# Reordering the end of an attention stage on GpSimd, VectorE and ScalarE, ahead of a gated mixture of experts

## The chip, the core and the metric

The kernel runs on one core of one Trainium2 chip. Five engines work side by side, each on its own queue of instructions in the order in which the program gives them: TensorE (PE in the rows; PEld is its loading of weights), VectorE (DVE), ScalarE (ACT), GpSimd (POOL) and SyncE (SP, which here issues every DMA). They wait for each other on semaphores only. The metric is the device time of one execution in microseconds (us), as the median of several runs.

## The reference, cut to what matters

```python
scores = q @ k^T / sqrt(64)                      # 2 batches x 8 heads, 768 positions, head size 64
scores = where(sink or within the window of 128, scores, -1e9)
attn = softmax(scores) @ v                       # laid out as x: 1536 tokens x 512
logits = x @ w_gate; P = exp(logits - max)       # 8 experts
8 times: normalise P over experts, then over tokens
y = sum over e of P[:, e] * (relu(x @ w1[e]) @ w2[e])     # inner width 1024
out = ((y @ w_a) * (y @ w_b)) @ w_out            # inner width 1536
```

All of it is in float32 and must keep about that precision.

## The kernel before, in words

**Precision.** A float32 product is made of three passes: each operand is split into a high part (a rounded copy, written by ScalarE) and a low part (operand minus high part, written by VectorE or GpSimd). `three_pass` multiplies high by high, low by high, high by low. So every operand of a matmul needs a copy on ScalarE and then a subtraction on another engine. `xoh` and `xol` are the parts of the tokens, `wsh` and `wsl` those of the first weights, `w2h` and `w2l` those of the second. `x32` (the tokens before the split) and `xol` share one place in memory, so a low part may be written only when everything that reads the unsplit values is done.

**Fewer products.** The products with the first weights go by a scheme of seven products in place of eight (`P1` to `P7`), for which both operands need sums and differences of their blocks. `weight_sums` on GpSimd makes four sums of a half of the weights (`sub` 0 or 1); `ws_hi` (ScalarE) and `ws_lo` (VectorE) then split that half in three pieces, of 512, 512 and 768 columns; the second piece needs two of the four sums, the third all four. `w_lo` counts the low pieces, three to a half. `output_sum` and `output_sums` make three differences of the attention's outputs, `token_parts_hi` and `token_parts_lo` split them, and `outputs_hi` and `outputs_lo` split the outputs themselves.

**Attention** goes over eight pairs of heads, p = 0 to 7 (`PAIRS` is 8), in a software pipeline. In `pair(p)`, which every engine has, TensorE makes the scores of pair p + 2 in six tiles of queries, two at a time, and turns (transposes) the probabilities of pair p + 1 in three turns. VectorE masks each tile of scores and finds its extreme (`mask_scores`), ScalarE takes the exponentials (`exps`). Each turn is copied out of PSUM by ScalarE for the first head and VectorE for the second (`copy_turned`); the next turn uses the same bank, so it waits for these copies. Then TensorE weighs the values (`weigh`), spreads the reciprocals of the sums (`widen`), and VectorE scales the result (`scale_outputs`). In `weigh`, the part on the sink positions waits for ScalarE's third copy; `widen` waits until VectorE has masked all tiles of pair p + 2, since both use the same banks.

**The end of attention.** No scores are left for pairs 6 and 7 to run beside, and the first weights must be split before the experts start. TensorE goes on with `logits_of(0)` (20 matmuls of 384 columns), and then with the first `group` of expert products, P1, P5, P2, P6, P3, P7 of the first half of the weights (six matmuls each), then P1 of the second half and P4 of the first. P6 adds to the bank of P1, so it waits until ScalarE has copied P1 out (`keep`); P4 waits for three additions on VectorE (`add_product`). P1 of each half waits for the three low pieces of that half. In program order around the change:

- GpSimd: ..., `token_parts_lo(5)`, `weight_sums(0, 1)`, `outputs_lo(6)`, `outputs_lo(7)`, `token_parts_lo(7)`, `weight_sums(1, 0)`. The second half's sums use the same scratch tile as the first half's, so they wait for `w_lo` = 3.
- VectorE, `pair(6)`: scaling of pair 6, three copies of turns, `take_wide`, the three differences of pair 6, `token_parts_lo(6)`, all six low pieces of the weights. Then `pair(7)`: scaling of pair 7 and its differences, then `logits_out(0)` and the first group.
- ScalarE, `pair(6)`: three copies of turns with `outputs_hi(6)` between them, `token_parts_hi(6)`, `ws_hi` of the second half. Then `outputs_hi(7)`, `token_parts_hi(7)`, and the first group, which starts with `keep` of P1.

`outputs_lo(6)` is what raises `out_lo` to 7. It waits for the high parts and, because of the shared memory, for the three differences of its pair. TensorE starts on the logits with

```python
pe.wait_ge(s["x_ready"], 1)           # token_parts_lo(6), on VectorE
pe.wait_ge(s["out_lo"], PAIRS - 1)    # outputs_lo(6), on GpSimd
```

Of the kernel before, what the change touches and what calls it, by code (L numbers as in the profile page):

```python
# [33 lines left out]
def build(nc, qT, kT, v, sizes, w_gate, w1, w2, w_a, w_b, w_out, out):  # L34
# [23 lines left out]
    PAIRS = HEADS // 2  # L58
# [19 lines left out]
    with ctx:  # L78
        def sem(name):
            return ctx.enter_context(nc.semaphore(name))  # L80
# [94 lines left out]
        s = {n: sem(n) for n in names}  # L175
# [28 lines left out]
        def t_parts_before(p):  # L204

            return min(p, 2 * B) + 2 * max(p - 2 * B, 0)
# [203 lines left out]
        def _(pool):  # L410
# [91 lines left out]
            def token_parts_lo(p):  # L502

                i, b = divmod(p, B)
                k = i % 2
                pool.wait_ge(s["t_hi"], t_parts_before(p) + 1)
                if i < 2:
                    nc.gpsimd.tensor_tensor(xol[:, 4, k, b, :], x32[:, 5, k, b, :],
                                            xoh[:, 4, k, b, :].bitcast(F32), ALU.subtract).then_inc(s["t_lo"], 1)
                else:  # L510
                    nc.gpsimd.tensor_tensor(xol[:, 5:7, k, b, :], x32[:, 5:7, k, b, :],
                                            xoh[:, 5:7, k, b, :].bitcast(F32), ALU.subtract)
                    pool.wait_ge(s["t_hi"], t_parts_before(p) + 2)
                    ins = nc.gpsimd.tensor_tensor(xol[:, 2, k, b, :], x32[:, 2, k, b, :],
                                                  xoh[:, 2, k, b, :].bitcast(F32), ALU.subtract)
                    if p == PAIRS - 1:
                        ins.then_inc(s["x_ready"], 1)
# [28 lines left out]
            with pool.If(fits == 1):  # L546
                for p in range(B):
                    sink_columns(p)
                second_pair_lo()
                sink_columns(B)  # L550
                for p in range(B):
                    sink_probabilities(p)
                for p in range(PAIRS - 2):
                    if p + 3 < PAIRS:
                        sink_columns(p + 3)
                    output_sums(p)
                    outputs_lo(p)
                    sink_probabilities(p + 2)
                    if p == PAIRS - 4:
                        pool.wait_ge(s["qk_lo"], 2 * PAIRS)  # L560
                        weight_sums(0, 0)
                    token_parts_lo(p)
                weight_sums(0, 1)
                outputs_lo(PAIRS - 2)
                outputs_lo(PAIRS - 1)

            token_parts_lo(PAIRS - 1)
# [20 lines left out]
        def _(pe):  # L588
# [130 lines left out]
            def logits_of(pi):  # L719

                if pi == 0:
                    pe.wait_ge(s["x_ready"], 1)
                    pe.wait_ge(s["out_lo"], PAIRS - 1)
                    pe.wait_ge(s["gate_lo"], 1)
                else:
                    pe.wait_ge(s["out_lo"], PAIRS)
                for half, terms in enumerate((((0, 0), (1, 2)), ((0, 0), (4, 0), (3, 2)))):
                    parts = [(x, op, kc, k) for op, kc in terms for k in range(2) for x in (xoh, xol)]
                    for at, (x, op, kc, k) in enumerate(parts):
                        mm = nc.tensor.matmul(ps[:, L_BANK[pi][half], 0:HT], wgs[:, kc + k, :], x[:, op, k, pi, :],  # L730
                                              start=(at == 0), stop=(at == len(parts) - 1))
                    mm.then_inc(s["logits_t"], 1)
# [117 lines left out]

            def group(n, pi, opening=False, closing=False):
                for name in ("P1", "P5", "P2", "P6", "P3", "P7"):
                    if name == "P2" and isinstance(n, int):
                        if n == 0 and pi == 1:
                            pe.wait_ge(s["csum_part"], 5)
                        elif n == 1 and pi == 0:
                            pe.wait_ge(s["gate_now"], 1)
                    unit_product(name, n, 0, pi)
                unit_product("P1", n, 1, pi)
                unit_product("P4", n, 0, pi)  # L860
                if opening:
                    pe.wait_ge(s["lt_done"], 2)
                unit_product("P5", n, 1, pi)
                if isinstance(n, int) and n == 0 and pi == 1:
                    column_total(4)
                unit_product("P2", n, 1, pi)
                if opening:
                    logits_of(1)
                for name in ("P6", "P3", "P7"):
                    unit_product(name, n, 1, pi)  # L870
                if opening:
                    turn_logits()
                project(n, pi, 0, (0,))
                if opening:
                    pe.wait_ge(s["logits_in"], 1)
                if isinstance(n, int) and n == 0 and pi == 1:
                    column_total(5)
                project(n, pi, 1, (0,))
                unit_product("P4", n, 1, pi)
                if closing:  # L880
                    turn_sums(0)
                    turn_sums(1)
                project(n, pi, 0, (1,), total_in(n, pi, 0))
                if closing:
                    turn_sums(2)
                    turn_sums(3)
                project(n, pi, 1, (1,))
                for k in range(2, HTILES):
                    if closing:
                        turn_sums(2 * k)  # L890
                        turn_sums(2 * k + 1)
                    project(n, pi, k, (0, 1), total_in(n, pi, k))
# [119 lines left out]
        def _(act):  # L1012
# [77 lines left out]
            def pair(p):  # L1090
                for q in range(TURNS):
                    if p >= 0 and p + 1 < PAIRS:
                        copy_turned(p + 1, q)
                    if p >= 0 and q < 2:
                        outputs_hi(p, q == 1)
                    if p >= 0 and q == 2 and p + 3 < PAIRS:
                        split_pair_hi(p + 3)
                    if p + 2 < PAIRS:
                        exps(p + 2, (2 * q, 2 * q + 1))
                    if p == -1:  # L1100
                        copy_turned(p + 1, q)
                if p == -1:
                    split_pair_hi(B)
                if 0 <= p < PAIRS - 1:
                    token_parts_hi(p)
                if p == PAIRS - 3:
                    ws_hi(0, 0, (0, 1, 2))
                if p == PAIRS - 2:
                    act.wait_ge(s["scores"], 2 * QT * PAIRS)
                    ws_hi(0, 1, (0, 1, 2))  # L1110

# [175 lines left out]
        def _(dve):  # L1287
# [149 lines left out]
            def pair(p):  # L1437
                if 0 <= p < PAIRS - 1:
                    row_sums(p + 1)
                if p >= 0:  # L1440
                    scale_outputs(p, 0)
                for q in range(TURNS):
                    if p >= 0 and p + 1 < PAIRS:
                        copy_turned(p + 1, q)
                    if p >= 0 and q == 0:
                        if p < PAIRS - 1:
                            reciprocals(p + 1)
                        scale_outputs(p, 1)
                    if p == PAIRS - 1:
                        output_sum(p, q)  # L1450
                    if p + 2 < PAIRS:
                        if p >= -1 or q > 0:
                            mask_scores(p + 2, (2 * q, 2 * q + 1))
                    if p == -1:
                        copy_turned(p + 1, q)
                    if p == -1:
                        if q == 1:
                            row_sums(p + 1)
                        elif q == 2:
                            reciprocals(p + 1)  # L1460
                if 2 <= p + 3 < PAIRS:
                    queries_lo(p + 3)
                if -1 <= p < PAIRS - 1:
                    take_wide(p + 1)
                if 2 <= p + 3 < PAIRS:
                    keys_lo(p + 3)
                if p == PAIRS - 2:
                    for x in range(3):
                        output_sum(p, x)
                    token_parts_lo(p)  # L1470
                    ws_lo(0, 0, (0, 1, 2))
                    ws_lo(0, 1, (0, 1, 2))

            def logits_out(pi):
# [432 lines left out]
```

## Time and profile before

| what | value |
|---|---|
| median of 3 runs | 1425.8 us (1424.84 to 1426.03) |
| the profiled execution's own time | 1426.09 us |
| its span, first to last instruction | 1424.2 us |
| TensorE busy in the span | 1393.9 us, 98% |
| VectorE, ScalarE, GpSimd busy | 778.3, 494.1, 210.8 us |
| mean granted TensorE clock | 0.996 |

The span leaves out 1.9 us ahead of the first and behind the last instruction. Start times in the rows count from the start of the span. A row of the timeline is: start, duration, engine, line of the kernel, operation, what it writes and reads, shapes, how often (neighbours of one kind are merged, and then the duration is that of all of them); in brackets the idle time ahead of it and what ended that.

### The profile page before, as it was taken

How to read it: one execution, taken by the hardware profiler on the slowest of the kernel's cores; microseconds unless marked ns; L12 is line 12 of the kernel's file. 1: busy time of each engine (PE TensorE's matmuls, PEld its weight loads, DVE VectorE, ACT ScalarE, POOL GpSimd, SP SyncE). 2: the span in 40 equal slices, each digit the busy share in tenths (PEclk: the TensorE clock that was granted, in tenths of full speed). 3: DMA queues.
4: the chain of work that ended last, by engine and by line, in shares of the span. 5: the costliest groups of instructions: out<-in, count | busy, mean ns of one | idle time of the engine just before them, and what ended most of it. 6: DMA issues, size and time to landing. Idle time of an engine off the chain costs nothing.

```text
span 1424.2 us, 21088 instructions
## 1 busy us (share of the span) xinstructions
PE 1393.9 (98%) x7600; PEld 1252.8 (88%) x7600; DVE 778.3 (55%) x1497; ACT 494.1 (35%) x1073; POOL 210.8 (15%) x273
## 2 busy tenths in 40 slices
PE   6997999999999999999999999999999999999999
PEld 5776888889998888899988889998888999999998
DVE  7875674544545354454535445454544666656665
ACT  6883232222324222232423223232322443232331
POOL 3353010110101011010101101010111321101100
PEclk9998999999999999999999999999999999999999
DMA  5310000101000010100001010000100011101002
GB/s 177 102 58 31 31 30 30 60 27 34 30 29 29 29 59 15 44 29 29 29 29 59 15 44 29 29 29 29 60 16 30 15 34 42 32 28 45 30 1 89
DMA packets 51516, 56.65 MB, mean 40 GB/s; under 512 B 4352, under 2 KB 39168, under 8 KB 51456
## 3 DMA queue, kind: packets, MB, share of 16 engines
q1 hardware_dynamic: 51456, 55.87, 11.9%
q8 instruction: 36, 0.59, 0.2%
q14 instruction: 24, 0.20, 0.0%
HBM read 52.71 MB, written 3.15 MB: 39 GB/s over the span
## 4 chain that ended last, share of the span: by engine, by line
PE 95%; DVE 1%; ACT 1%; issue 1%; DMA 0%; POOL 0%; SPq 0%; DVEq 0%
PE ps L704 30%; PE ps L706 30%; PE ps L705 30%; PE ps L628 1%; PE ps L666 1%; PE ps L607 1%; ACT pr L1056 1%; PE ps L643 1%; PE ps L730 1%; PE ps L775 1%; DMA rq<-in_q_dram 0%; PE ps L676 0%; DVE acc L1821 0%; ACT pt L1063 0%; DVE pr L1366 0%
## 5 line engine op out<-in xcount | busy, mean ns | idle before, releaser
L704 PE MATMUL ps<-xoh,wsh 128*128 128x384 f32 x1232 | 413.5, 336 | 0.0
L706 PE MATMUL ps<-xol,wsh 128*128 128x384 f32 x1232 | 412.5, 335 | 0.0
L705 PE MATMUL ps<-xoh,wsl 128*128 128x384 f32 x1232 | 412.1, 335 | 0.0
L704 PE MATMUL ps<-w2h,hh 128*128 128x512 f32 x912 | 360.5, 395 | 0.0
L706 PE MATMUL ps<-w2l,hh 128*128 128x512 f32 x912 | 359.8, 395 | 0.0
L705 PE MATMUL ps<-w2h,hl 128*128 128x512 f32 x912 | 359.6, 394 | 0.0
L1668 DVE SCALAR_TENSOR_TENSOR acc<-ps,g_now,acc 128x512 f32<-128x512 f32 x180 | 135.1, 751 | 201.7 <-PE ps L706 201.7
L704 PEld LDWEIGHTS ps<-xoh,wsh 128*128 128x128 f32 x1232 | 231.3, 188 | 3.8
L705 PEld LDWEIGHTS ps<-xoh,wsl 128*128 128x128 f32 x1232 | 231.3, 188 | 3.7
L706 PEld LDWEIGHTS ps<-xol,wsh 128*128 128x128 f32 x1232 | 231.2, 188 | 0.0
L706 PEld LDWEIGHTS ps<-w2l,hh 128*128 128x128 f32 x912 | 171.7, 188 | 39.8
L704 PEld LDWEIGHTS ps<-w2h,hh 128*128 128x128 f32 x912 | 171.9, 188 | 35.9
L705 PEld LDWEIGHTS ps<-w2h,hl 128*128 128x128 f32 x912 | 171.8, 188 | 35.7
L468 POOL TENSOR_TENSOR sst<-raw 128x256 f32<-128x256 f32 x44 | 32.8, 745 | 1037.9 <-DVE wsl L1433 1037.9
L1162 ACT COPY st<-ps 128x384 f32<-128x384 f32 x96 | 46.1, 480 | 375.8 <-PE ps L706 375.8
L1641 DVE TENSOR_TENSOR st<-ps,st 128x384 f32<-128x384 f32 x96 | 53.5, 558 | 125.6 <-PE ps L706 125.6
L1641 DVE TENSOR_TENSOR ab<-ps,ab 128x384 f32<-128x384 f32 x96 | 53.5, 558 | 81.8 <-PE ps L706 81.7
L1649 DVE SCALAR_TENSOR_TENSOR hl<-ps,hh 128x384 fp32r<-128x384 f32 x64 | 35.7, 557 | 77.5 <-ACT hh L1175 76.9
L1037 ACT CAST wsh<-raw 128x512 fp32r<-128x512 f32 x88 | 52.0, 621 | 61.5 <-POOL raw L470 61.5
L1433 DVE TENSOR_TENSOR wsl<-raw,wsh 128x512 fp32r<-128x512 f32 x88 | 61.1, 709 | 17.0 <-ACT wsh L1037 17.0
L1175 ACT ACTIVATE hh<-ps 128x384 fp32r<-128x384 f32 x64 | 31.5, 491 | 106.1 <-PE ps L706 106.1
L1162 ACT COPY ab<-ps 128x384 f32<-128x384 f32 x96 | 46.1, 480 | 55.8 <-PE ps L706 55.8
(153 smaller groups left out, 1295.5 us busy)
## 6 DMA issues: line engine op xcount, KB each, us to landing
raw<-in_w_dram SPq DMA_DIRECT2D x32, 512.0 KB, 3.4
raw<-in_w_dram SPq DMA_DIRECT2D x16, 1024.0 KB, 5.4
rk<-in_k_dram SPq DMA_DIRECT2D x8, 384.0 KB, 3.8
rq<-in_q_dram SPq DMA_DIRECT2D x8, 384.0 KB, 4.5
vs<-in_v_dram SPq DMA_DIRECT2D x8, 384.0 KB, 4.2
raw<-in_w_a_dram SPq DMA_DIRECT2D x6, 512.0 KB, 3.4
raw<-in_w_b_dram SPq DMA_DIRECT2D x6, 512.0 KB, 3.6
raw<-in_w_out_dram SPq DMA_DIRECT2D x6, 512.0 KB, 3.6
```

The source lines that it names most:

```text
L468: nc.gpsimd.tensor_tensor(s1, a21, a22, ALU.add).then_inc(s["s_sum"], 1)
L607: mm = nc.tensor.matmul(ps[:, bank + a, 0:width[j]], q[rows, queries], kk[rows, keys], start=(x == 0), stop=(x == 2))
L704: nc.tensor.matmul(o, ah, bh, start=first, stop=False, skip_group_check=True)
L705: nc.tensor.matmul(o, al, bh, start=False, stop=False, skip_group_check=True)
L706: return nc.tensor.matmul(o, ah, bl, start=False, stop=last, skip_group_check=True)
L1037: nc.scalar.copy(ws_piece(wsh, sub, j), ws_raw(sub, j)).then_inc(s["w_hi"], 1)
L1162: nc.scalar.copy((st, ab)[sub][:, slot, :], ps[:, bank_of(sub, name), 0:HT]).then_inc(s["kept"], 1)
L1175: nc.scalar.activation(hh[:, 2 * sub + 1, 0, :], ps[:, bank_of(sub, "P4"), 0:HT], ACT.Relu)\
L1433: nc.vector.tensor_tensor(ws_piece(wsl, sub, j), ws_raw(sub, j), ws_piece(wsh, sub, j).bitcast(F32), ALU.subtract)\
L1641: nc.vector.tensor_tensor(t, ps[:, bank_of(sub, name), 0:HT], t, ALU.add).then_inc(s["c_add"], 1)
L1649: nc.vector.scalar_tensor_tensor(out=hl[:, 2 * sub + m, half, :], in0=src, scalar=0.0, in1=hh[:, 2 * sub + m, half, :].bitcast(F32), op0=A ...
L1668: ins = nc.vector.scalar_tensor_tensor(out=acc[:, tile, :], in0=ps[:, Y_BANK + k % 2, :], scalar=g_now[:, tile:tile + 1], in1=acc[:, tile, ...
```

## The change

GpSimd takes the low parts of the outputs of pair 6 ahead of the second half's weight sums. VectorE makes the first low piece of the first half of the weights before its copies of the turns of pair 7, the three differences of pair 6 between its second and third copy, and the other two pieces after `take_wide`; the low parts of pair 6's differences, the differences of pair 7 and the second half's pieces come after the scaling of pair 7. ScalarE splits the second half of the weights after the outputs of pair 7 instead of before. TensorE waits for the low parts of pair 6's differences (`x_ready`) ahead of P6 of the first group instead of ahead of the logits, which don't read them. And in every `pair(p)` with p from 0 to 5, ScalarE makes its second copy of a turn after the exponentials of one tile instead of two, and three tiles' exponentials follow it.

```diff
@@ GpSimd
                     token_parts_lo(p)
+                outputs_lo(PAIRS - 2)
                 weight_sums(0, 1)
-                outputs_lo(PAIRS - 2)
                 outputs_lo(PAIRS - 1)
@@ TensorE, logits_of
                 if pi == 0:
-                    pe.wait_ge(s["x_ready"], 1)
                     pe.wait_ge(s["out_lo"], PAIRS - 1)
                     pe.wait_ge(s["gate_lo"], 1)
@@ TensorE, group
                 for name in ("P1", "P5", "P2", "P6", "P3", "P7"):
+                    if name == "P6" and opening:
+                        pe.wait_ge(s["x_ready"], 1)
@@ ScalarE, pair
                     if p + 2 < PAIRS:
-                        exps(p + 2, (2 * q, 2 * q + 1))
+                        exps(p + 2, (2 * q, 2 * q + 1) if p < 0 else ((0,), (1, 2, 3), (4, 5))[q])
...
-                if p == PAIRS - 2:
+                if p == PAIRS - 1:
                     act.wait_ge(s["scores"], 2 * QT * PAIRS)
                     ws_hi(0, 1, (0, 1, 2))
@@ VectorE, pair
                 if p >= 0:
                     scale_outputs(p, 0)
+                if p == PAIRS - 2:
+                    ws_lo(0, 0, (0,))
                 for q in range(TURNS):
                     if p >= 0 and p + 1 < PAIRS:
                         copy_turned(p + 1, q)
+                    if p == PAIRS - 2 and q == 1:
+                        for x in range(3):
+                            output_sum(p, x)
                     if p >= 0 and q == 0:
                         if p < PAIRS - 1:
                             reciprocals(p + 1)
                         scale_outputs(p, 1)
-                    if p == PAIRS - 1:
-                        output_sum(p, q)
...
                 if p == PAIRS - 2:
+                    ws_lo(0, 0, (1, 2))
+                if p == PAIRS - 1:
+                    token_parts_lo(p - 1)
                     for x in range(3):
                         output_sum(p, x)
-                    token_parts_lo(p)
-                    ws_lo(0, 0, (0, 1, 2))
                     ws_lo(0, 1, (0, 1, 2))
```

## Rows read from the trace of the kernel before

**Rows 1.** Who TensorE waited for over the span: total, times, longest.
```profile
PE ps L730 <- issue: 10.3, 1, 10.3
...
PE ps L628 <- ACT pt L1063: 4.9, 6, 0.8
```

**Rows 2.** Busy time by engine in stretches: PE, PEld, DVE, ACT, POOL, then the granted clock.
```profile
112.00:114.00 2.00, 0.00 (x0) 0.00 (x0) 1.83 (x3) 0.00 (x0) 0.62 (x1) 1.00 0.00 0
114.00:116.00 2.00, 0.00 (x0) 0.00 (x0) 0.10 (x1) 0.62 (x1) 1.84 (x4) 0.61 0.78 240
126.00:1424.00 1298.00, 1294.17 (x6564) 1171.82 (x6562) 685.83 (x1197) 404.80 (x807) 156.38 (x194) 1.00 0.10 34
```

**Rows 3.** TensorE's timeline from the last weighing to P4 of the first group.
```profile
108.90 0.82 PE L676 MATMUL ps<-pt,vz 128*64 128x128 f32 x12
119.98 0.66 PE L730 MATMUL ps<-xoh,wgs 128*128 128x384 f32 x1 [10.26 <-issue]
...
125.69 0.33 PE L704 MATMUL ps<-xoh,wsh 128*128 128x384 f32 x1
...
132.97 0.33 PE L704 MATMUL ps<-xoh,wsh 128*128 128x384 f32 x1
```

**Rows 4.** GpSimd's timeline there: low parts, the first weight sum, pair 6's low parts.
```profile
100.97 1.84 POOL L511 TENSOR_TENSOR xol<-x,xoh 128x768 fp32r<-128x768 f32 x1
...
113.38 1.04 POOL L468 TENSOR_TENSOR sst<-raw 128x256 f32<-128x256 f32 x1 [9.62 <-DVE wsl L1433]
...
117.14 0.99 POOL L481 TENSOR_TENSOR xol<-x,xoh 128x384 fp32r<-128x384 f32 x1
118.09 1.79 POOL L484 TENSOR_TENSOR xol<-x,xoh 128x384 fp32r<-128x384 f32 x1
```

**Rows 5.** VectorE's timeline there: copies of turns, differences, low pieces of the weights.
```profile
102.99 0.69 DVE L1386 COPY pt<-ps 128x512 f32<-128x512 f32 x1 [1.66 <-PE ps L676]
...
106.35 0.56 DVE L1386 COPY pt<-ps 128x384 f32<-128x384 f32 x1 [1.53 <-PE ps L628]
...
107.69 0.55 DVE L1412 TENSOR_TENSOR x<-x 128x384 f32<-128x384 f32 x1
...
111.08 1.29 DVE L1433 TENSOR_TENSOR wsl<-raw,wsh 128x512 fp32r<-128x512 f32 x2
112.28 0.95 DVE L1433 TENSOR_TENSOR wsl<-sst,wsh 128x768 fp32r<-128x768 f32 x1
```

**Rows 6.** ScalarE's timeline there: high pieces of the weights, the last differences.
```profile
100.88 1.14 ACT L1037 CAST wsh<-raw 128x512 fp32r<-128x512 f32 x2
...
115.25 0.62 ACT L1037 CAST wsh<-raw 128x512 fp32r<-128x512 f32 x1 [4.62 <-POOL raw L470]
...
121.18 0.83 ACT L1086 CAST xoh<-x 128x768 fp32r<-128x768 f32 x1 [0.68 <-DVE x L1415]
```

**Rows 7.** GpSimd and VectorE side by side in the last stage, on SBUF operands.
```profile
1196.34 0.74 POOL L468 TENSOR_TENSOR sst<-raw 128x256 f32<-128x256 f32 x1 [19.86 <-DVE wsl L1433]
1197.16 1.07 POOL L470 TENSOR_TENSOR raw<-raw 128x256 f32<-128x256 f32 x1
1198.19 1.19 POOL L471 TENSOR_TENSOR sst<-sst,raw 128x256 f32<-128x256 f32 x1
...
1196.71 2.06 DVE L1808 TENSOR_TENSOR w2l<-raw,w2h 128x512 fp32r<-128x512 f32 x2
```

**Rows 8.** The third copy of a turn and what follows it, pairs 1 and 4.
```profile
48.23 0.56 DVE L1386 COPY pt<-ps 128x384 f32<-128x384 f32 x1 [0.49 <-PE ps L628]
...
49.09 0.56 ACT L1063 COPY pt<-ps 128x512 f32<-128x512 f32 x1
...
50.20 0.39 PE L676 MATMUL ps<-pt,vz 128*64 128x128 f32 x4
...
85.30 0.57 ACT L1063 COPY pt<-ps 128x512 f32<-128x512 f32 x1
...
86.02 0.39 PE L676 MATMUL ps<-pt,vz 128*64 128x128 f32 x4
```

## The prediction

> **What bounds the kernel now.** I read the busy times by stretch first. From 126 us on TensorE is busy 1294.2 of 1298.0 us at a granted clock of 1.00 [rows 2], and the change touches nothing there; so any gain lies in the first 126 us. The view of who TensorE waited for names two waits that the change could reach [rows 1]: one of 10.3 us ahead of the first logits (L730), and six that add up to 4.9 us, at most 0.8 us each, ahead of a turn (L628), for ScalarE's copy (L1063).
>
> The first wait is read in four timelines. TensorE ends the last weighing at 108.90 + 0.82 = 109.72 us and starts the logits at 119.98 [rows 3]. The row blames no engine, so I looked for what ends just before 119.98. It is GpSimd's second low part of pair 6: 118.09 + 1.79 = 119.88 [rows 4]. That is the `out_lo` wait. It is late because the weight sums of the second half stand ahead of it in GpSimd's queue, and these had waited until 113.38 for VectorE's low pieces [rows 4], which VectorE made between 111.08 and 113.23 [rows 5]. So the chain is VectorE's low pieces, four sums, two low parts.
>
> The gap costs more than itself. The granted clock is 1.00 for some time into it and then falls (0.61 as the mean of 114 to 116 us) [rows 2]: to the lower of the two levels, 1.2 instead of 2.4 GHz. The 20 logits matmuls then take 125.69 - 119.98 = 5.71 us. At the full clock, 42 matmuls of the same 384 columns take 132.97 - 125.69 = 7.28 us [rows 3], 0.173 us each, so 20 would take 3.47 us. The slow clock costs 2.24 us.
>
> **The end of attention, step by step.** I keep the clock of the trace and take off what the loop gains at the end.
>
> *VectorE's early piece.* ScalarE writes the first two high pieces from 100.88 to 102.0 [rows 6], so the low piece can start near 101.5, in the 1.66 us that VectorE idles ahead of its copy at 102.99 [rows 5]. It would fit, but GpSimd then runs an instruction from 100.97 to 102.81 [rows 4], and rows 7 show that such neighbours take turns. There VectorE's two subtractions take 2.06 us, where two of that shape take 1.29 [rows 5]; GpSimd's sums take 1.07 and 1.19 instead of 0.74; and the times fit if whoever comes second waits until about 0.15 us before the other's end. So the piece runs from 102.7 to 103.3 and the copies behind it, the reciprocals and `widen` are 0.3 us late. Cost 0.3 us.
>
> *The differences of pair 6.* Three at 0.55 [rows 5] are 1.65 us, in the 1.53 us that VectorE idles ahead of its third copy at 106.35 [rows 5]: 0.1 us over, which TensorE does not see, since it weighs the first half meanwhile. They end by 106.7.
>
> *The low parts of pair 6.* Nothing else is ahead of them on GpSimd: 2 x 1.0 us [rows 4], 106.8 to 108.8. That is before the weighing ends, now at 110.0. So the logits start at 110.0 at the full clock, end at 113.5, and without another wait P6 would start at 116.6 (three products of 1.04 us) and P4 at 120.8. Before, P4 started at 132.97 [rows 3]. The bound of this part is 132.97 - 120.8 = 12.2 us: 10.26 of gap less the 0.3, and 2.24 of clock.
>
> *What is late next.* GpSimd's weight sums now run while VectorE has its own SBUF work, and ScalarE's queue holds `token_parts_hi(7)` and `keep` of P1 behind `ws_hi`, which waits for those sums. VectorE's second and third pieces wait for the low part that GpSimd is running (until 108.6) and end by 110.1; only then may the sums start. VectorE scales pair 7 from PSUM until 111.0 and has five SBUF subtractions (0.95 + 4 x 0.55 = 3.15 us [rows 5]) against four sums of 0.74 [rows 7]. Taking turns, the second sum ends at 112.5, the fourth at 114.4, the last difference at 115.3. ScalarE makes the second high piece (0.62) by 113.1 and the third (0.83) by 115.3, then the differences' high parts (0.83 and about 0.4) [rows 6], and keeps P1 by 116.9. P6 waits 0.3 us for that. VectorE's three pieces of the second half (0.69, 0.69, 0.95) then meet the two low parts of pair 7 (1.0 each): the last ends at 118.95, `w_lo` = 6, 1.1 us before P1 of the second half wants it. Behind it on VectorE come two copies of logits and the addition for P2 (0.55 each), a 512-column piece of the second weights that must wait for GpSimd's 1.84 us low part, and the additions for P3 and P7. These end at 122.1 where P4 could have started at 120.8. P4 waits 1.4 us in all, the 0.3 included.
>
> The bounds of this unseen wait: nothing, if the two engines did not meet, and about 5 us, if each of the eleven meetings between 108 and 121 us cost a whole sum less the overlap (0.74 - 0.15 = 0.6 each, 6.5) with the slack of 1.3 taken off. I take 1.4, because the turns of rows 7 are the same operations of the same sizes. This end then gives 12.2 - 1.4 = 10.8 us.
>
> The Trainium skill, "SBUF — State Buffer", section "Who interferes with whom", says that a VectorE instruction with two SBUF inputs and a GpSimd instruction that reads SBUF share a port pair, that whoever starts first keeps it for the whole instruction, and that the other blocks. It speaks against the new order, which puts both engines' SBUF work into the same microseconds. The trace agrees, with 1.07 and 1.19 for sums that take 0.74 [rows 7] and 1.79 for a low part that takes 0.99 [rows 4]. By the rule the sum is the one above; without it this part would be 12.5 us.
>
> *The moved waits.* `x_ready` comes with VectorE's low parts at about 112.9, P6 starts at 116.6 or later: hidden by logits and three products. If that cover were gone it would cost 2.9 us. The two loads that SP issues on `w_lo` = 3 and 6 serve the next step of the experts, two whole groups of products later: hidden.
>
> **The loop, step by step.** With the second copy one tile (two exponentials) earlier, the wait of 0.82 us ahead of the third turn goes in all six pairs. But TensorE then meets ScalarE's third copy, which has the same work ahead of it as before. In pair 1 that copy ends at 49.09 + 0.56 = 49.65, where TensorE used it at 50.20 [rows 8]: it can come 0.5 us earlier, not 0.8. VectorE's masks, the other condition for `widen`, come forward by the 0.49 us for which it idled ahead of its third copy [rows 8], so they allow the same. Pairs 0 to 3 are alike: 4 x 0.5 = 2.0 us. In pairs 4 and 5 ScalarE has one cast more ahead of its third copy: it ends at 85.30 + 0.57 = 85.87, used at 86.02 [rows 8]: 0.1 each at best. Sum 2.1 us. Bounds: nothing, and 4.9 if the whole wait went [rows 1]; I take 2.1, because the rows of the third copy hold it there. The exponentials that now come behind the copy are read by TensorE only in the next turn, several us later.
>
> **Sum.** 10.8 + 2.1 = 12.9. The profiled execution took 1426.09 us (span 1424.2 and 1.9 around it), which gives 1413.2; the median of the runs is 0.3 lower, so I predict 1412.9 us. A difference of 0.2% (2.9 us) is about what a measurement of this kernel can tell from no change.
>
> **The rivals.**
>
> *The engines don't get in each other's way.* If their instructions interleave without loss, no piece is late, P4 starts unhindered, and the gain is 12.5 + 2.1 = 14.6: 1411.2. Against it stand rows 7; for it, that much of VectorE's work there reads PSUM.
>
> *The loop gains nothing.* Something else than the copies holds the pace of a pair, for instance VectorE's masks behind its third copy: 10.8 alone, 1415.0. For it: 0.1 us of slack in pairs 4 and 5; against it the 0.5 in four pairs.
>
> *The queue of ScalarE or VectorE is later than I make it.* If the turn-taking costs 2 us more than the 1.4 (a long low part of GpSimd that gets in ahead at the wrong moment, 1.84 us), P4 starts at 124.2: 1414.9; at the bound of 5 us, 1416.5.
>
> *Slower.* ScalarE now waits for GpSimd's fourth sum with `keep` of P1 queued behind it, and P6 waits for that. Each us by which the sum is late past 114.1 goes straight to the end. It turns into a loss only if the sum comes later than about 127.5, 13 us after my estimate, and into one that can be measured at about 130.5. Four sums and the two low parts ahead of them are 5 us of work, so nothing in the rows makes such a wait: it would take an `out_lo` or `w_lo` that comes much later than read here.
>
> *No change.* The logits wait for something that I have not seen and that also ends near 119.9, such as the load of the gate's weights. The low part that ends 0.10 us before the start makes this unlikely: 1424 to 1426 us.
>
> **How the numbers follow.** My forecast 0.53, no interference 0.17, no gain in the loop 0.13, later queues 0.12, no change 0.03, slower 0.02. All of the first four gain more than 2.9 us: faster 0.95, same 0.03, slower 0.02. The range goes from just under the best case, 1411.2, to the bound of the later queues with part of the loop's gain lost, 1416.5; the two ends leave out about one in ten, the last two cases and a little more.
>
> **What would show it.** In the profile after, the wait ahead of L730 is gone or under 1 us, the clock stays at 1.00, and the logits take 3.5 us. The six waits of L628 on L1063 are gone, with waits of L676 on L1063 in their place, and pairs 0 to 3 are 0.5 us shorter, 4 and 5 by 0.1. TensorE waits about 1 to 2 us in P6 or P4 for ScalarE's copy of P1 or VectorE's additions, and GpSimd's sums between 110 and 115 us are stretched. The prediction is wrong if the logits still wait, if the clock falls, or if a wait of several us stands between P2 and P4.

## The result and the profile after

The median fell from 1425.55 us (1424.84 to 1426.03, 4 runs) to 1412.78 us (1412.62 to 1413.0, 4 runs): a ratio of 0.9911, with a 95% interval of 0.9894 to 0.9928, and 12.77 us gained. Forecast were 1412.9 us and 12.9. The profiled execution took 1412.62 us, its span is 1410.8, and the mean granted clock rose from 0.996 to 1.000.

Who TensorE waited for, in the kernel after (engine, line, for whom; us in total, times, longest), answers to [rows 1]:

```profile
PE ps L607 <- DVE wsl L1356: 9.8, 1, 9.8
PE ps L628 <- ACT pt L1064: 1.3, 2, 0.8
PE ps L676 <- ACT pt L1064: 1.2, 3, 0.5
...
PE ps L704 <- DVE st L1646: 0.9, 1, 0.9
PE ps L643 <- DVE esum L1380: 0.5, 1, 0.5
PE ps L704 <- ACT st L1163: 0.3, 1, 0.3
```

The wait of 10.3 us ahead of the logits is gone; no row is left for their line, now L729. The first row stands at the start of the kernel, in code that the change doesn't touch. The two waits of L628 that are left (at 20.57 and 23.08 us) lie in `pair(-1)`, which the change leaves as it was, so the six of the loop are gone. In the last three rows are the new waits at `widen`, P6 and P4, 1.7 us together.

TensorE's timeline of the kernel after (start, duration, engine, line, operation, in brackets the wait and its releaser) answers to [rows 3] and [rows 8]:

```profile
46.99 1.30 PE L666 MATMUL ps<-pt,vs 128*64 128x256 f32 x12
48.34 0.44 PE L676 MATMUL ps<-pt,vz 128*64 128x128 f32 x4
...
82.91 0.44 PE L676 MATMUL ps<-pt,vz 128*64 128x128 f32 x4 [0.46 <-ACT pt L1064]
...
101.09 1.53 PE L643 MATMUL ps<-ident,esum 128*64 128x128 f32 x24 [0.47 <-DVE esum L1380]
...
106.12 0.82 PE L676 MATMUL ps<-pt,vz 128*64 128x128 f32 x12
106.87 0.44 PE L729 MATMUL ps<-xoh,wgs 128*128 128x384 f32 x1
...
110.45 0.33 PE L704 MATMUL ps<-xoh,wsh 128*128 128x384 f32 x1
...
114.05 0.41 PE L704 MATMUL ps<-xoh,wsh 128*128 128x384 f32 x1 [0.32 <-ACT st L1163]
...
119.35 0.44 PE L704 MATMUL ps<-xoh,wsh 128*128 128x384 f32 x1 [0.90 <-DVE st L1646]
```

The logits start at 106.87, right behind the weighing (106.12 + 0.82 = 106.94), and take 110.45 - 106.87 = 3.58 us in place of 5.71. P6 starts at 114.05, P4 at 119.35.

With the starts of pairs 0 and 6 from the same view (31.19 and 102.81 before, 30.39 and 99.52 after), the 13.4 us between the two spans split up:

| stretch | before | after | gained |
|---|---|---|---|
| start of the span to pair 0 | 31.19 | 30.39 | 0.80 |
| pairs 0 to 5 | 71.62 | 69.13 | 2.49 |
| start of pair 6 to P4 | 30.16 | 19.83 | 10.33 |
| behind P4 | 1291.23 | 1291.45 | -0.22 |

The 0.80 is not put down to the change: the code ahead of pair 0 is the same, and over all the kernels below, with one trace each, the start of pair 0 varies between 30.4 and 31.1 us. Without it, 12.6 us are left, near the 12.77 of the medians.

The stretches of [rows 2] in the kernel after (busy time of PE, PEld, DVE, ACT, POOL, then the granted clock):

```profile
110.00:112.00 2.00, 2.00 (x13) 2.00 (x12) 1.97 (x3) 0.59 (x2) 1.44 (x2) 1.00 0.04 14
112.00:114.00 2.00, 1.73 (x10) 1.41 (x9) 2.00 (x3) 2.00 (x5) 1.46 (x2) 1.00 0.03 8
114.00:116.00 2.00, 1.95 (x11) 1.98 (x12) 2.00 (x2) 1.81 (x4) 2.00 (x2) 1.00 0.02 4
```

The clock stays at 1.00. VectorE, which had 0.10 us of work between 114 and 116 us before, is now busy all the time, beside GpSimd. What that does is seen in the two timelines. VectorE in the kernel after, which answers to [rows 5]:

```profile
98.39 1.91 DVE L1434 TENSOR_TENSOR wsl<-raw,wsh 128x512 fp32r<-128x512 f32 x1 [0.17 <-ACT wsh L1038]
...
108.82 1.09 DVE L1428 TENSOR_TENSOR xol<-x,xoh 128x384 fp32r<-128x384 f32 x1
109.83 1.09 DVE L1413 TENSOR_TENSOR x<-x 128x384 f32<-128x384 f32 x1
...
112.32 2.10 DVE L1434 TENSOR_TENSOR wsl<-raw,wsh 128x512 fp32r<-128x512 f32 x2
114.35 1.77 DVE L1434 TENSOR_TENSOR wsl<-sst,wsh 128x768 fp32r<-128x768 f32 x1
...
118.29 1.01 DVE L1646 TENSOR_TENSOR st<-ps,st 128x384 f32<-128x384 f32 x2
```

GpSimd in the kernel after, which answers to [rows 4]:

```profile
97.92 1.83 POOL L511 TENSOR_TENSOR xol<-x,xoh 128x768 fp32r<-128x768 f32 x1
...
103.71 1.01 POOL L481 TENSOR_TENSOR xol<-x,xoh 128x384 fp32r<-128x384 f32 x1 [2.55 <-DVE x L1418]
104.67 1.01 POOL L484 TENSOR_TENSOR xol<-x,xoh 128x384 fp32r<-128x384 f32 x1
107.24 0.74 POOL L468 TENSOR_TENSOR sst<-raw 128x256 f32<-128x256 f32 x1 [1.56 <-DVE wsl L1434]
108.06 1.43 POOL L470 TENSOR_TENSOR raw<-raw 128x256 f32<-128x256 f32 x1
...
110.58 0.94 POOL L473 TENSOR_TENSOR sst<-raw,sst 128x256 f32<-128x256 f32 x1
112.54 1.33 POOL L481 TENSOR_TENSOR xol<-x,xoh 128x384 fp32r<-128x384 f32 x1 [1.02 <-DVE x L1418]
113.84 1.46 POOL L484 TENSOR_TENSOR xol<-x,xoh 128x384 fp32r<-128x384 f32 x1
```

The low parts of pair 6 end at 105.68, 1.2 us ahead of the logits. The early piece (98.39) takes 1.91 us and ends only 0.55 us behind GpSimd's row that started before it; alone a piece takes 0.69. The reciprocals that `widen` (L643) waits for stand behind it on VectorE. The two pieces of the second half take 2.10 where two took 1.29, the third 1.77 instead of 0.95 [rows 5], and GpSimd's low parts beside them 1.33 and 1.46 instead of 1.0.

### The profile page after: what moved, and what is told of

It is laid out like the page before. It is cut to its first block, busy times and chain, and to the rows that moved or that the text cites. A ratio compares the mean times of both kernels' runs of the same rounds, so it can differ in the third digit from the quotient of the medians.

```text
span 1410.8 us, 21089 instructions
## 1 busy us (share of the span) xinstructions
PE 1391.1 (99%) x7600; PEld 1248.3 (88%) x7600; DVE 783.4 (56%) x1497; ACT 494.0 (35%) x1073; POOL 212.8 (15%) x273
## 4 chain that ended last, share of the span: by engine, by line
PE 95%; ACT 2%; DVE 2%; issue 0%; POOL 0%; DMA 0%; SPq 0%; DVEq 0%; ACTq 0%; POOLq 0%
PE ps L704 30%; PE ps L706 30%; PE ps L705 30%; ACT pr L1057 2%; PE ps L666 1%; PE ps L628 1%; PE ps L607 1%; PE ps L774 1%; PE ps L643 1%; PE ps L676 1%; DMA rq<-in_q_dram 0%; ACT pt L1064 0%; DVE acc L1826 0%; PE ps L729 0%; DVE wsl L1434 0%
```

## The experiments

Each group of runs had the kernel before beside it, with medians of 1425.49 (e1 to e4), 1425.21 (e5 to e8) and 1425.72 us (e9, e10). The gain is the difference to that median; the change as it is gained 12.77. Of e5 to e10, whose differences from the change are near a microsecond, the traces say more than the medians.

| run | median us (range) | ratio, 95% interval | gain us |
|---|---|---|---|
| e1, the loop alone | 1423.31 (1422.6 to 1423.64) | 0.9984 [0.9975, 0.9994] | 2.2 |
| e2, the end alone | 1415.13 (1414.78 to 1415.36) | 0.9928 [0.9911, 0.9944] | 10.4 |
| e3, sums first | 1419.5 (1418.94 to 1422.01) | 0.9962 [0.9947, 0.9976] | 6.0 |
| e4, `x_ready` early | 1414.56 (1413.92 to 1415.15) | 0.9926 [0.9909, 0.9942] | 10.9 |
| e5, last low parts later | 1411.74 (1411.48 to 1412.1) | 0.9905 [0.989, 0.9921] | 13.5 |
| e6, first piece late | 1412.76 (1412.41 to 1413.44) | 0.9913 [0.99, 0.9927] | 12.4 |
| e7, ScalarE's cast later | 1412.81 (1412.35 to 1413.21) | 0.9913 [0.9899, 0.9926] | 12.4 |
| e8, high pieces early | 1413.43 (1413.02 to 1413.87) | 0.9917 [0.9903, 0.993] | 11.8 |
| e9, e5 to e7 together | 1411.29 (1411.09 to 1411.88) | 0.9901 [0.9884, 0.9918] | 14.4 |
| e10, e9 and a fourth | 1411.34 (1411.1 to 1411.64) | 0.99 [0.9883, 0.9916] | 14.4 |

**e1 and e2** split the change. e1 is the kernel before with only this line; e2 is the kernel after with it put back:

```
- exps(p + 2, (2 * q, 2 * q + 1))
+ exps(p + 2, (2 * q, 2 * q + 1) if p < 0 else ((0,), (1, 2, 3), (4, 5))[q])
```

> The kernel before with ScalarE's second copy of a turn moved alone. My theory: TensorE's wait moves from the third turn to ScalarE's third copy, pairs 0 to 3 are about 0.5 us shorter and 4 and 5 about 0.1: 2.1 to 2.5 us less than before, near 1423.3, with the wait ahead of the logits as it was (10.3 us). Rival, the whole 4.9 us of the six waits goes: near 1420.7. Rival, nothing is gained, since something else holds the pace of a pair: 1425.6. [...]

> The changed kernel with ScalarE's second copy put back behind two tiles. My theory: the two parts add up, so this is the changed kernel plus 2.1 to 2.5 us: near 1415.1, with the logits starting as the last weighing ends and the waits at P6 and P4 of the first group as in the changed kernel (0.3 and 0.9 us). Rival, the end of attention needed the earlier copies to be in time: later than 1416.5.

Both came as expected. The two gains, 2.2 and 10.4, add up to 12.5 of the 12.77 when they are taken unrounded, so within the noise the parts neither help nor hinder each other. In e1 the wait ahead of the logits stands as before:

```profile
117.01 0.66 PE L730 MATMUL ps<-xoh,wgs 128*128 128x384 f32 x1 [10.27 <-issue]
```

All that the loop gains is thus passed on to the end, and the logits start as much earlier as TensorE comes to them. In e2 the six waits of the loop are back (L628 for ScalarE's copy: 5.4 us, 7 times, the one of `pair(-1)` among them) and the waits at P6 and P4 are the 0.3 and 0.9 us of the change. One trace shows that the parts do meet a little: `widen` waits 0.25 us in e2, 0.47 in the change.

```profile
103.81 1.53 PE L643 MATMUL ps<-ident,esum 128*64 128x128 f32 x24 [0.25 <-DVE esum L1380]
```

**e3** is the kernel after with GpSimd's two calls in their old order; all else of the new order stays.

```
- outputs_lo(PAIRS - 2)
  weight_sums(0, 1)
+ outputs_lo(PAIRS - 2)
```

> The changed kernel with only GpSimd's two lines put back: the weight sums of the second half ahead of the low parts of pair 6. My theory, that this order is what held the logits: they wait again, for four sums that start at 107.2 us and two low parts behind them, stretched by VectorE's work, to about 114, a gap of 7 us; the waits at P6 and P4 (1.5 us) go, and the clock falls or not at the end of the gap: 1417.5 to 1420.5. Rival, that VectorE's and ScalarE's new orders alone free TensorE: under 1414.

Of the 12.8 us, 6.8 are lost again. TensorE's timeline of e3 names the reason:

```profile
113.67 0.69 PE L729 MATMUL ps<-xoh,wgs 128*128 128x384 f32 x1 [6.18 <-POOL xol L484]
```

And the stretches of e3 (columns as above) show the clock:

```profile
110.00:112.00 2.00, 0.00 (x0) 0.00 (x0) 1.97 (x3) 0.83 (x1) 1.92 (x3) 1.00 0.02 8
112.00:114.00 2.00, 0.33 (x1) 0.33 (x2) 2.00 (x3) 0.83 (x1) 1.61 (x2) 0.55 0.03 8
114.00:116.00 2.00, 2.00 (x7) 2.00 (x7) 2.00 (x4) 0.51 (x1) 1.83 (x2) 0.50 0.01 4
```

The low parts come behind the four sums again, and all the rest of the new order takes only 4 of the 10 us off the wait. TensorE is idle for 6.2 us, the granted clock falls to the lower level, and the logits take 119.69 - 113.67 = 6.02 us. In return there are no waits at P6 and P4: TensorE comes later than the copies and additions that it would have waited for. So 6.2 of wait and 2.4 of clock, less the 1.6 that these waits cost the change, are 7.0, near the 6.8 measured. GpSimd's order is what the larger part of the gain hangs on. No run exchanges these two calls alone in the kernel before: that the gain needs this order is shown, that the order by itself would bring it is not.

**e4** is the kernel after with the wait for `x_ready` back ahead of the logits (and no longer ahead of P6).

```
  def logits_of(pi):
      if pi == 0:
+         pe.wait_ge(s["x_ready"], 1)
```

> The changed kernel with only the wait for the low parts of pair 6's differences put back ahead of the logits. My theory: those come at 109.9 us, so the logits start 3.0 us later than in the changed kernel, and the waits at P6 and P4, 1.5 us, go because their engines get that time: 1.5 us more, near 1414.3; the granted clock stays at 1.00 over a gap of 3 us. Rival, the moved wait is worth its whole 3 us: 1415.8. Rival, it is worth nothing: 1412.8.

It costs 1.8 us. TensorE's timeline of e4:

```profile
110.04 0.44 PE L730 MATMUL ps<-xoh,wgs 128*128 128x384 f32 x1 [3.00 <-DVE xol L1427]
```

The wait is 3.0 us, near the 2.9 that the prediction gave for the cover of the moved wait. It costs less than it lasts, since P6 and P4 no longer wait: 3.0 - 1.6 = 1.4. The traced execution, the fastest of the four, bears that out: from the start of pair 0 to P4 it takes 120.90 - 30.48 = 90.42 us, where the change takes 88.96. What the rest of the 1.8 is stays open. The granted clock was 1.00 throughout this gap in the traced execution.

**e5** lets GpSimd start the low parts of pair 7 only when VectorE has made its three pieces of the second half.

```
  weight_sums(0, 1)
+ pool.wait_ge(s["w_lo"], 6)
  outputs_lo(PAIRS - 1)
```

> The changed kernel with one wait more on GpSimd: the low parts of pair 7 start only when VectorE's three low pieces of the second half of the weights are done. My theory, that these two engines' turn-taking makes the wait at P4: the pieces take 2.2 us instead of 3.8, VectorE's additions are in time, the wait of 0.9 us (1.06 with its restart) goes, and the low parts still come ahead of the second logits: 1.0 us less, near 1411.8. Rival, VectorE's queue is simply too long there: no change, 1412.8. Rival, the low parts are then late for the second logits: later than 1413.

VectorE's timeline of e5 shows the pieces without a neighbour, at their own durations:

```profile
112.70 1.28 DVE L1435 TENSOR_TENSOR wsl<-raw,wsh 128x512 fp32r<-128x512 f32 x2
113.90 0.95 DVE L1435 TENSOR_TENSOR wsl<-sst,wsh 128x768 fp32r<-128x768 f32 x1
```

In the view of who TensorE waited for in e5, P4's row is gone, and only P6's is left for this line:

```profile
PE ps L705 <- ACT st L1164: 0.3, 1, 0.3
```

From P1 to P4 it now takes 118.77 - 110.83 = 7.94 us, where the change takes 119.35 - 110.45 = 8.90: 1.0 us less, of which the medians show 0.7 to 1.0. GpSimd's low parts started at 114.93 rather than 112.54 us, and no wait of TensorE names them. So VectorE's turns with GpSimd are what made P4 wait. The additions are now just in time: they end at 117.71 + 1.01 = 118.72, 0.05 us ahead of P4.

**e6** takes away the early piece, whose place is held by a wait, and makes all three behind `take_wide`.

```
- ws_lo(0, 0, (0,))
+ dve.wait_ge(s["w_hi"], 1)
...
- ws_lo(0, 0, (1, 2))
+ ws_lo(0, 0, (0, 1, 2))
```

> The changed kernel with VectorE's first low piece back behind the copy of the reciprocals (the wait for its high piece stays where it was). The wait of 0.5 us ahead of the spreading of the reciprocals goes, since the piece no longer has to take turns with GpSimd's 1.84 us instruction, but the third piece ends at the same time as in the changed kernel (107.1 us), so the sums and all behind them are where they were. My theory: TensorE comes 0.5 us earlier to P6 and P4 and waits there 0.5 us longer: no change, 1412.8. Rival, the early piece costs its 0.5 us: 1412.3. Rival, it had bought time for the sums: 1413.3.

No difference, as expected. `widen`'s wait of 0.47 us is gone, and P6's has grown by 0.59, from 0.32 to 0.91 (TensorE's timeline of e6):

```profile
114.85 0.41 PE L704 MATMUL ps<-xoh,wsh 128*128 128x384 f32 x1 [0.91 <-ACT st L1163]
...
120.15 0.44 PE L704 MATMUL ps<-xoh,wsh 128*128 128x384 f32 x1 [0.89 <-DVE st L1646]
```

VectorE's third piece ends 7.71 us behind the start of pair 6 (107.90 - 100.19), 7.58 in the change. So the sums, ScalarE's third piece and `keep` of P1 behind it come 0.1 us later than in the change, and TensorE, which comes 0.46 earlier, waits for them at P6. P4's wait, behind that one, is as it was.

**e7** moves ScalarE's second cast of the outputs in pairs 4 and 5 behind its third copy, to take away what the prediction had named as the bound there.

```
- if p >= 0 and q < 2:
-     outputs_hi(p, q == 1)
+ if p >= 0 and q == 0:
+     outputs_hi(p, False)
+ if p >= 0 and q == (2 if 4 <= p < PAIRS - 2 else 1):
+     outputs_hi(p, True)
```

> The changed kernel with ScalarE's second cast of outputs behind the third copy of a turn in pairs 4 and 5. My theory, that in these pairs ScalarE's third copy is what TensorE waits for and this cast is the 0.4 us that sets them apart from pairs 0 to 3: 0.4 us less in each, near 1412.0, both pairs at 11.4 us. Rival, GpSimd, which is busy all through pair 5, gets its low parts later and hands the loss on: 1412.8 or more.

This missed: 1412.81 where 1412.0 was expected, and the rival, that GpSimd hands the loss on, came in. Its mechanism in the loop held. Pairs 4 and 5 became as short as pairs 0 to 3: pair 4 goes from 76.34 to 87.72 us, 11.38 instead of 11.80. It is given back in pair 6 (TensorE's timeline of e7):

```profile
101.54 1.53 PE L643 MATMUL ps<-ident,esum 128*64 128x128 f32 x24 [1.33 <-DVE esum L1382]
```

GpSimd's timeline of e7 shows why:

```profile
83.35 1.00 POOL L481 TENSOR_TENSOR xol<-x,xoh 128x384 fp32r<-128x384 f32 x1 [2.44 <-ACT xoh L1076]
...
98.37 1.83 POOL L511 TENSOR_TENSOR xol<-x,xoh 128x768 fp32r<-128x768 f32 x1
```

The late cast delays GpSimd's first low part (83.35 instead of 80.65), and from 87 us on GpSimd has hardly any idle time to make that good. Its long low part ends at 100.20, which is 1.09 us behind the start of pair 6 at 99.11; in the change it ends at 99.75, 0.23 us behind 99.52. VectorE's early piece waits for it, and `widen` for VectorE: 0.86 us more, just the growth of the wait from 0.47 to 1.33.

**e8** puts ScalarE's high pieces of the second half back ahead of the outputs of pair 7.

```
- if p == PAIRS - 1:
+ if p == PAIRS - 2:
      act.wait_ge(s["scores"], 2 * QT * PAIRS)
      ws_hi(0, 1, (0, 1, 2))
```

> The changed kernel with ScalarE's split of the second half of the weights back ahead of the outputs of pair 7. ScalarE then keeps P1 about 1.0 us later, after the third piece, two casts of outputs and two of differences, so P6 waits 1.3 instead of 0.3 us. My theory: P4's wait for VectorE, which doesn't depend on it, takes that up, and nothing changes, 1412.8 to 1413.1. Rival, the 1.0 us comes on top: 1413.8.

It lies between the two expectations: 0.6 to 1.0 us above the change by the medians, 0.6 by the traces (start of pair 0 to P4: 89.57 us against 88.96). TensorE's timeline of e8:

```profile
115.62 0.41 PE L704 MATMUL ps<-xoh,wsh 128*128 128x384 f32 x1 [1.14 <-ACT st L1163]
...
120.69 0.44 PE L704 MATMUL ps<-xoh,wsh 128*128 128x384 f32 x1 [0.67 <-DVE st L1646]
```

P6 waits 0.8 us longer, because ScalarE stands waiting for the sums with the casts of pair 7 behind it, and P4 only 0.2 us less, for VectorE's piece of the second weights, ahead of the last additions, took 2.27 us there beside GpSimd's long low part (0.93 in the change).

**e9** joins the edits of e5, e6 and e7: e6's takes away the early piece that spoiled e7, and e5's the wait at P4 that e6 and e7 kept.

> The changed kernel with three of the edits above together: VectorE's first low piece back behind the copy of the reciprocals, ScalarE's second cast of outputs behind the third copy in pairs 4 and 5, and GpSimd's low parts of pair 7 behind VectorE's pieces. My theory, that the cast's 0.8 us in the loop was lost only because the early piece waits for GpSimd: with that piece gone no wait stands ahead of the spreading of the reciprocals (it was 1.3 us with the cast moved alone), so the last weighing ends 1.3 us earlier than in the changed kernel, P6 waits 0.5 us longer for ScalarE, P4 hardly waits: 1.8 us less, near 1411.0. Rival, the end of attention is held by GpSimd and takes all of it back but the 1.0 of the low parts: 1411.8.

It takes 1411.29 us, 1.5 us below the change by the medians, and 1.7 against the kernel before of its own group: the fastest that ran here, with e10 level. That is nearer to the 1411.0 expected than to the rival's 1411.8. All pairs take 11.38 us; from the start of pair 0 to the logits it takes 75.17 us (105.71 - 30.54) instead of 76.48, the 1.3 us expected; no wait is listed for `widen` or P4, and from pair 0 on one is left in TensorE's timeline of e9:

```profile
113.50 0.41 PE L705 MATMUL ps<-xoh,wsh 128*128 128x384 f32 x1 [0.92 <-ACT st L1166]
```

**e10** is e9 and tries for that wait as well: ScalarE keeps P1 and P5 ahead of `token_parts_hi(7)`.

```
- token_parts_hi(PAIRS - 1)
...
  keep("P1", n, 0, pi, 0)
  keep("P5", n, 0, pi, 2)
+ if opening:
+     token_parts_hi(PAIRS - 1)
```

> The same with ScalarE's high parts of pair 7's differences behind its copies of P1 and P5 in the first group. P1 is then kept 1.15 us earlier and P6's wait of 0.3 to 0.9 us goes. My theory: 0.8 us less than the three edits, near 1410.2, if VectorE's additions still come in time for P4. Rival, VectorE's additions are then what P4 waits for and take it up: 1411.0.

No further gain: 1411.34 where 1410.2 was expected. P6's wait is gone, and TensorE's timeline of e10 has two others:

```profile
115.55 0.45 PE L705 MATMUL ps<-xoh,wsh 128*128 128x384 f32 x1 [0.50 <-ACT st L1166]
...
118.14 0.44 PE L705 MATMUL ps<-xoh,wsh 128*128 128x384 f32 x1 [0.23 <-DVE st L1650]
```

P7 waits for ScalarE's copy of P6, which now stands behind the casts that were moved, and P4 for the additions. The two list 0.73 us in place of 0.92, and each costs a little more than it lists (last section), so the end is as long as in e9: 87.27 us from pair 0 to P4 (118.14 - 30.87), 87.28 in e9. The rival had named the additions alone.

## Why the prediction was right, step by step

| step of the prediction | forecast | measured |
|---|---|---|
| logits wait, and their slow clock | gone | gone (106.87, clock 1.00) |
| length of the logits | 3.47 | 3.58 |
| early piece, `widen` late | 0.3 | 0.47 |
| wait at P6 | 0.3 | 0.32 listed, 0.48 late |
| waits at P6 and P4 together | 1.4 | 1.22 listed, P4 1.62 late |
| the end in all | 10.8 | 10.33 |
| pairs 0 to 3, each | 0.5 | 0.55 |
| pairs 4 and 5, each | 0.1 | 0.14 |
| the loop in all | 2.1 | 2.49 |

**The chain ahead of the logits** was the one read from [rows 3] to [rows 5]: VectorE's pieces, the sums, the low parts. e3, which restores only the order of sums and low parts, brings a wait of 6.2 us back and the lower clock with it. The rival that the logits wait for something unseen falls.

**The turns of VectorE and GpSimd** were worked out by the rule read from [rows 7], that whoever comes second waits until about 0.15 us before the other's end. It holds in both directions. The early piece waits for GpSimd until 99.75 - 0.15 = 99.60 and ends 0.70 later, at 100.30. GpSimd's second sum, which comes while VectorE is at work, takes 1.43 us instead of 0.74. The Trainium skill, "SBUF — State Buffer", section "Who interferes with whom", says that a VectorE instruction with two SBUF inputs contends with a GpSimd instruction that reads SBUF, and that the one that comes second is blocked until the first is done. The trace agrees but for the last 0.15 us: the early piece takes 1.91 us instead of 0.69. e5, where the pieces take 1.28 and 0.95 us again, shows that without the meetings P4 would not have waited. These waits are made by no semaphore of the program; that the engines wait for each other on semaphores only, as the head of the document has it, leaves them out. The rival of no interference (1411.2 us) falls with the stretched rows; only e9 and e10, whose edits take some of the meetings away, come to such a time. The rival of later queues did not come in: laid on the clock of the trace before (3.3 us later), the fourth sum ends at 114.8 (forecast 114.4), the third piece at 119.4 (118.95), the additions at 122.6 (122.1) and P4 starts at 122.6 (122.2). Each step is 0.4 to 0.5 late. The first of it is the early piece, the term of 0.3 that measured 0.47: by the same clock GpSimd's instruction ahead of it starts 0.24 later than in the kernel before (97.92 + 3.29 = 101.21, against 100.97 in [rows 4]), because GpSimd came forward by less than TensorE did, which the prediction had not counted. In e2, where the loop gains nothing, `widen` starts only 0.28 late. In all the end is 0.47 short of the forecast: the logits start 0.14 later, they take 0.11 longer, and P4 comes 1.62 late (119.35 - 110.45 - 7.28) instead of 1.4.

**The loop.** The prediction said that the third copy has the same work ahead of it as before, and the traces show it to the hundredth: in pair 1 of the kernel before, ScalarE's copy ends 49.65 - 43.13 = 6.52 us behind the start of the pair. In the kernel after it ends at 47.72 + 0.57 = 48.29, with the pair's start at 41.77, which is 6.52 too:

```profile
47.72 0.57 ACT L1064 COPY pt<-ps 128x512 f32<-128x512 f32 x1
```

TensorE uses it at 48.34, 0.05 behind its end, where it had come 0.55 behind [rows 8]. In pair 4 the copy ends 6.94 us behind the start in both. So the wait moved to the third copy, as forecast. In pairs 0 to 3 it is too short to be listed: between the starts at 46.99 and 48.34 lie 1.35 us, where there were 1.14 with nothing to wait for. e7 shows the same from the other side: with one cast less ahead of the third copy, pairs 4 and 5 go to 11.38 us. The rival without a gain in the loop (1415.0 us) falls with e1. The term of 2.1 was 0.4 too small. Four times 0.5 and twice 0.1, the prediction's own parts, are 2.2. The other 0.3 is the part of a pair behind the third copy, which the prediction took as unchanged: it became 0.05 shorter in each of the six (in pair 1 from 4.86 to 4.81 us, 53.15 - 48.34).

**The moved wait** for `x_ready` was hidden as costed: VectorE's row ends 3.0 us behind the start of the logits and 4.1 ahead of P6, and e4 pays for it when it is put back. The loads on `w_lo` made no wait of TensorE.

**The errors cancel**: the end gave 0.5 less, the loop 0.4 more. That the forecast of 1412.9 lies 0.1 from the median is partly this luck.

## What to carry to other kernels

When the bound engine waits at the seam of two stages, list what stands ahead of the missing operand in each queue and ask which of it the next stage wants later: here more than half of the gain was lost when two calls on GpSimd went back to their old order (e3). A reordering that fills idle time puts work of two engines side by side, so cost it by turns, from a place in the trace where the same operations meet; the small waits that are left mostly move to the next copy when pushed (e6, e7, e10). A wait that is taken away is worth only the slack of the next operand that is due, which the trace of before shows: here 0.55 of 0.8 us in four pairs and 0.14 in two.

## What the runs showed of the hardware

A wait in the middle of TensorE's stream of products costs about 0.15 us more than the trace lists. The listed time counts from the end of the matmul ahead, and in the stream a matmul starts 0.16 us before that end (one every 0.17 us, each 0.33 long in the trace); a wait loses this overlap too. P6, due at 113.57 by the matmuls ahead of it (113.05, 113.22, 113.40), started at 114.05: 0.48 late with 0.32 listed. P4, due at 118.29, was 1.06 late with 0.90 listed, and P6 1.09 with 0.92 in e9. At `widen`, where the overlap is 0.04 us, it was 0.51 with 0.47. After each of these waits of P6 and P4 the second matmul also starts 0.25 or 0.28 us behind the first instead of 0.17.

A gap of 3.0 us left the granted clock at 1.00 in the traced execution (e4); one of 6.2 let it fall to 0.50, and it was at 1.00 again in the stretch from 120 us (e3).

In the first 31 us equal matmuls take different times from one execution to the next. Two matmuls of L607 (64x272, a low by a high part) take 0.43 us at 19.45 in the kernel before and 0.29 at 18.62 in the one after, and the granted clock reads 1.00 there in both. Such differences are all that the traces show for the 0.8 us ahead of pair 0. Why the short times begin sooner in one execution stays open.
